# Eight small changes at the two ends of a fused attention and expert kernel

### Which function is being tuned?

```python
# attention: B 2, H 8, S 768, D 64; lam is one decay for each head
for b in range(nb):                       # blocks of 64 positions
    intra = einsum('bhic,bhjc->bhij', qb, kb) * Dmask      # lam ** (i - j), i >= j
    intra = einsum('bhij,bhjd->bhid', intra, vb)
    inter = einsum('bhid,bhde->bhie', qb * lam_pow, kv_state)
    out[:, :, sl] = intra + inter
    kv_state = lam_block * kv_state + einsum('bhsd,bhse->bhde', kb_dec, vb)
# dense layers: 1536 tokens, 512 -> 2048 -> 512
h = x @ w_in
x = maximum(0.01 * h, h) @ w_out
# experts: 512 -> 1024 -> 512, one of 8 for each token
logits = x @ w_gate + modality_bias[modality_id]
e_idx = argmax(logits)
out[mask] = gate_w * (maximum(x[mask] @ w1[e], 0) @ w2[e])
```

### What was edited?

- Two scans (a running product) on VectorE make the first 64 powers of each parity of heads, and one doubling makes the rest; before, seven doublings did. lam gets a tile of its own.
- The first chunk's values take the four even heads after the first half of its products and the four odd heads after the second.
- The third update (chunk 2) goes to two banks of PSUM, and the state is added in two halves, each with a semaphore; the next chunk's state part starts after the first half.
- The fifth scores wait for the third state where they waited for the fourth; VectorE makes the fourth state after the low part of chunk 3.
- VectorE's order in the head: the products of chunk 1 come before the low part of chunk 0, and those of the later chunks are moved likewise.
- SyncE's loads of chunks 1 to 4 and of the first weights wait for an earlier load than before.
- The second set of nine `warm` matmuls is gone; the last one has six where it had five.
- The third narrow piece at the end goes to VectorE, in a bank of its own, and its matmuls come first; ScalarE's other two wait for the narrow matmuls only.

```diff
@@ -30,7 +30,8 @@
 WSEM = 4
 WLOAD = 64
 ORDER = (0, 1, 4, 5, 2, 3, 6, 7)
-WARM = (6, 9, 5)
+BY_PARITY = (0, 4, 2, 6, 1, 5, 3, 7)
+WARM = (6, 6)
 E = 8
 FE = 1024
 FC2 = FE // P
@@ -52,6 +53,7 @@
 WIDE = DM - NARROW
 PLACES = 4 * MIX
 PWW = 264
+FIRST = 64
 QR = 32
 QS = P // QR
 BG = BLK // QR
@@ -118,6 +120,7 @@
         state = place("state", [P, PAIRS, D], F32)
         state_dec = place("state_dec", [P, PAIRS, D], F32)
         pw = place("pw", [PAIRS, PWW, 2], F32)
+        lam_p = place("lam_p", [PAIRS, 2], F32)
         of_pair = place("of_pair", [PAIRS, PAIRS, D], F32)
         fill = place("fill", [P, (SLOTS + PAD) // P, 2], I32)
         zrow = place("zrow", [1, DM], F32)
@@ -278,6 +281,8 @@
 
             if isinstance(n, int) and n == LEAD - 1:
                 return psum[:, score_bank(n), 0:PAIRS * D]
+            if isinstance(n, int) and n == LEAD - 2:
+                return psum[:, score_bank(n):score_bank(n) + 2, 0:2 * D]
             at = out_bank(n) + 1 if isinstance(n, int) else 7
             return psum[:, at, 2 * P:2 * P + PAIRS * D]
 
@@ -296,7 +301,7 @@
         MIX_H = (MISC, HB[0], HB[1])
         MIX_T = (HB[2], MISC, HB[0])
 
-        MIX_Y = HB[1]
+        MIX_Y = (HB[1], HB[1], HB[2])
 
         def logit_bank(t):
             return bank(ACC + 1 if t == BLOCKS - 1 else T_PS)
@@ -319,6 +324,8 @@
         s_kd = sem("k_decayed")
         s_sd = sem("state_decayed")
         s_st = sem("state_ready")
+        s_up_half = sem("third_update_half_done")
+        s_st_half = sem("third_state_half_ready")
         s_o = sem("attn_out_done")
         s_up = sem("state_update_done")
         s_xh = sem("x_hi_ready")
@@ -426,7 +433,7 @@
             def load_kv(n, slot):
                 sp.dma_start(kv_of(slot).rearrange("p a b -> p (a b)"), attn_kv[n]).then_inc(s_kv[slot], 16)
 
-            sp.dma_start(pw[:, P + 1, :], lam.rearrange("(p t) -> p t", t=2)).then_inc(s_in, 16)
+            sp.dma_start(lam_p[:], lam.rearrange("(p t) -> p t", t=2)).then_inc(s_in, 16)
             load_qk(0, 0)
             load_kv(0, 0)
 
@@ -436,16 +443,15 @@
             sp.dma_start(decay_mask[:].rearrange("p a i t -> p a (i t)"),
                          bass.AP(tensor=pow_d.tensor, offset=2, ap=[[2, P], [2 * PWW, PAIRS], [1, 2 * P]])).then_inc(s_mask, 16)
             load_qk(1, 1)
-            sp.wait_ge(s_mask, 16)
             load_kv(1, 1)
             load_qk(2, 2)
+            sp.wait_ge(s_mask, 16)
+            load_kv(2, 2)
             sp.wait_ge(s_qk[1], 16)
-            load_kv(2, 2)
+            load_qk(3, 3)
             sp.wait_ge(s_kv[1], 16)
-            load_qk(3, 3)
+            load_kv(3, 3)
             sp.wait_ge(s_qk[2], 16)
-            load_kv(3, 3)
-            sp.wait_ge(s_kv[2], 16)
 
             def next_qk(n, u, done):
                 sp.wait_ge(s_sc, 2 * done + 2)
@@ -484,16 +490,17 @@
                 dense_out(f, r)
 
             dense_in(0, s_wi0)
+            sp.wait_ge(s_kv[2], 16)
+            next_qk(LEAD, 0, 0)
             sp.wait_ge(s_qk[3], 16)
-            next_qk(LEAD, 0, 0)
+            dense_out(0, 0)
             sp.wait_ge(s_kv[3], 16)
-            dense_out(0, 0)
+            dense_slice(1, 1, None)
             sp.wait_ge(s_wi0, WLOAD - 16)
-            dense_slice(1, 1, None)
-            sp.wait_ge(s_qk[0], 32)
             for u in range(2):
                 if u == 0:
                     next_kv(LEAD, 0, 0)
+                    sp.wait_ge(s_qk[0], 32)
                 else:
                     next_chunk(LEAD + u, u, u)
                 for f in (2 * u + 2, 2 * u + 3):
@@ -830,7 +837,7 @@
             act.wait_ge(s_wi0, WLOAD - 16)
             act.sem_inc(s_wd[0], WLOAD - 16)
             split_in(0, 0, 0, False)
-            attn(LEAD - 2, out_bank(LEAD - 2), shared=True)
+            attn(LEAD - 2, out_bank(LEAD - 2))
             attn(LEAD - 1, out_bank(LEAD - 1))
             act.wait_ge(s_wd[0], WLOAD)
             split_out(0, 0, 0, False)
@@ -996,9 +1003,9 @@
                 act.wait_ge(s_mht, q + 1)
                 nc.scalar.activation(hT_m[:, q, :], bank(MIX_T[q])[:, 0:2 * P], ACT.Relu).then_inc(s_mr, 1)
             act.wait_ge(s_mg, MIX)
-            act.wait_ge(s_md, 2 * MIX)
-            for q in range(MIX):
-                nc.scalar.activation(y_m[q * MR:(q + 1) * MR, WIDE:], bank(MIX_Y)[MX:, q * NARROW:(q + 1) * NARROW], ACT.Copy,
+            act.wait_ge(s_md, MIX)
+            for q in range(MIX - 1):
+                nc.scalar.activation(y_m[q * MR:(q + 1) * MR, WIDE:], bank(MIX_Y[q])[MX:, q * NARROW:(q + 1) * NARROW], ACT.Copy,
                                      scale=gate_m[MX:, q:q + 1]).then_inc(s_my, 1)
 
 
@@ -1012,8 +1019,13 @@
             nc.vector.memset(pw[:, 2 * P + 1:, :], 0.0).then_inc(s_rt, 1)
             nc.vector.memset(seen[:], 0.0).then_inc(s_rt, 1)
             dve.wait_ge(s_in, 16)
-            step = 1
-            count = 4
+            dve.wait_ge(s_rt, 4)
+            for side in range(2):
+                nc.vector.tensor_tensor_scan(pw[:, P + 1:P + 1 + FIRST, side], lam_p[:, side:side + 1].broadcast_to([PAIRS, FIRST]),
+                                             pw[:, P:P + 1, side].broadcast_to([PAIRS, FIRST]), 1.0, ALU.mult, ALU.mult
+                                             ).then_inc(s_rt, 1)
+            step = FIRST
+            count = 6
             while step < P:
                 dve.wait_ge(s_rt, count)
                 nc.vector.tensor_tensor(pw[:, P + 1 + step:P + 1 + 2 * step, :], pw[:, P + 1:P + 1 + step, :],
@@ -1036,21 +1048,35 @@
                                             bank(b + half).rearrange("p (h i) -> p h i", h=4),
                                             decay_mask[:, :, :, half], ALU.mult).then_inc(s_pr, 1)
 
-            def finish(n, b, sb_, first=False, reset=False, last=False):
-
-                if not last:
-                    dve.wait_ge(s_up, n + 3)
-                    dve.wait_ge(s_sd, n + 1)
+            def new_state(n, sb_, first=False, reset=False):
+                dve.wait_ge(s_up, n + 3)
+                dve.wait_ge(s_sd, n + 1)
                 if reset:
                     nc.vector.memset(state[:], 0.0).then_inc(s_st, 1)
                 elif first:
                     nc.vector.tensor_copy(state[:].rearrange("p a b -> p (a b)"), sb_).then_inc(s_st, 1)
-                elif not last:
+                else:
                     nc.vector.tensor_tensor(state[:].rearrange("p a b -> p (a b)"), sb_,
                                             state_dec[:].rearrange("p a b -> p (a b)"), ALU.add).then_inc(s_st, 1)
+
+            def state_by_halves(n):
+
+                dve.wait_ge(s_sd, n + 1)
+                for half, (done, ready) in enumerate(((s_up_half, s_st_half), (s_up, s_st))):
+                    dve.wait_ge(done, n + 3 if half else 1)
+                    nc.vector.tensor_tensor(state[:, half::2, :], state_of(n)[:, half, :].rearrange("p (a b) -> p a b", a=2),
+                                            state_dec[:, half::2, :], ALU.add).then_inc(ready, 1)
+
+            def chunk_lo(n, b):
                 dve.wait_ge(s_xh, n + 1)
                 nc.vector.tensor_tensor(by_halves(x_rows(n, 1)), out_of(b), by_halves(x_rows(n, 0)).bitcast(F32),
                                         ALU.subtract).then_inc(s_xl, 1)
+
+            def finish(n, b, sb_, reset=False, last=False):
+
+                if not last:
+                    new_state(n, sb_, reset=reset)
+                chunk_lo(n, b)
 
             for e in range(E):
                 nc.vector.memset(e_down[:, e:e + 1], float(E - e))
@@ -1063,12 +1089,17 @@
             last.then_inc(s_rt, 1)
             SETUP += 1
             scale(0, 0, score_bank(0), masks=True)
-            finish(0, out_bank(0), state_of(0), first=True)
+            new_state(0, state_of(0), first=True)
             scale(1, 1, score_bank(1))
-            for n in range(1, LEAD):
-                if n + 1 < LEAD:
-                    scale(n + 1, (n + 1) % 2, score_bank(n + 1))
-                finish(n, out_bank(n), state_of(n))
+            chunk_lo(0, out_bank(0))
+            scale(2, 0, score_bank(2))
+            new_state(1, state_of(1))
+            chunk_lo(1, out_bank(1))
+            scale(3, 1, score_bank(3))
+            state_by_halves(2)
+            chunk_lo(2, out_bank(2))
+            chunk_lo(3, out_bank(3))
+            new_state(3, state_of(3))
 
             def leaky(n, r):
                 dve.wait_ge(s_hc, n + 1)
@@ -1394,6 +1425,10 @@
             dve.wait_ge(s_mids, 16 * MIX)
             for q in range(MIX):
                 nc.vector.tensor_copy(gate_m[MX:, q:q + 1], ids_m[q * MR:(q + 1) * MR, 1:2].bitcast(F32)).then_inc(s_mg, 1)
+            dve.wait_ge(s_mg, MIX)
+            dve.wait_ge(s_md, 1)
+            nc.vector.tensor_scalar(y_m[(MIX - 1) * MR:MX, WIDE:], bank(MIX_Y[MIX - 1])[MX:, (MIX - 1) * NARROW:MIX * NARROW],
```

(42 more changed lines are left out.)

### What did one profiled run look like?

One profiled execution on the slowest core, in us unless ns is written; L12 is line 12 of the kernel. 1 busy time (PEld: TensorE's weight loads), 2 busy tenths in 40 slices (PEclk: granted clock), 3 DMA queues, 4 the chain that ended last, 5 costly groups with the idle time before them and its releaser, 6 DMA issues.

```text
span 481.9 us, 8808 instructions
## 1 busy us (share of the span) xinstructions
PE 470.6 (98%) x3116; PEld 392.1 (81%) x3117; DVE 192.2 (40%) x419; ACT 168.6 (35%) x289; POOL 207.2 (43%) x213
## 2 busy tenths in 40 slices
PE   7899999999999999999999999999999999999995
PEld 4678788878777888887788888879999999999964
DVE  3543433333344822222454246676631356131212
ACT  1253333333445343444544455562110253010011
POOL 5776646446424446644444567623112235030102
PEclk9999999999999999999999999999999999999999
DMA  6897444452003090000390000123115878811101
GB/s 210 296 292 251 135 136 131 129 174 55 1 2 87 0 336 12 0 0 0 87 351 1 1 1 1 44 54 80 27 62 195 276 273 257 284 51 36 45 2 44
DMA packets 31725, 53.20 MB, mean 110 GB/s; under 512 B 8859, under 2 KB 19739, under 8 KB 31696
## 3 DMA queue, kind: packets, MB, share of 16 engines
q1 hardware_dynamic: 26352, 45.77, 29.8%
q0 software_dynamic: 2624, 7.03, 4.4%
q10 hardware_dynamic: 2720, 0.02, 0.3%
HBM read 46.40 MB, written 6.61 MB: 110 GB/s over the span
## 4 chain that ended last, share of the span: by engine, by line
PE 94%; DVE 2%; DMA 1%; issue 1%; ACT 1%; POOL 0%; ACTq 0%; DVEq 0%; POOLq 0%
PE psum L1498 10%; PE psum L1506 9%; PE psum L1500 9%; PE psum L1499 9%; PE psum L1507 9%; PE psum L1508 9%; PE psum L1575 5%; PE psum L1576 5%; PE psum L1577 5%; PE psum L1591 5%; PE psum L1593 5%; PE psum L1592 5%; PE psum L1442 3%; PE psum L1416 2%; PE psum L1435 1%; PE psum L1705 1%
## 5 line engine op out<-in xcount | busy, mean ns | idle before, releaser
L647 POOL TENSOR_TENSOR wi_lo<-wd_raw,wi_hi 128x512 fp32r<-128x512 f32 x48 | 62.1, 1294 | 128.9 <-ACT wi_hi L821 128.7
L1498 PE MATMUL psum<-xT,wi_lo 128*128 128x512 f32 x192 | 76.7, 399 | 0.0
L1506 PE MATMUL psum<-act_lo,wo_hi 128*128 128x512 f32 x192 | 75.5, 393 | 0.4 <-DVE act_lo L1078 0.4
L1500 PE MATMUL psum<-xT,wi_hi 128*128 128x512 f32 x192 | 74.9, 390 | 0.0
L1508 PE MATMUL psum<-act_hi,wo_hi 128*128 128x512 f32 x192 | 74.8, 389 | 0.0
L1499 PE MATMUL psum<-xT,wi_hi 128*128 128x512 f32 x192 | 74.8, 389 | 0.0
L1507 PE MATMUL psum<-act_hi,wo_lo 128*128 128x512 f32 x192 | 74.7, 389 | 0.0
L1075 DVE SCALAR_TENSOR_TENSOR act_f<-psum,act_f 128x512 f32<-128x512 f32 x48 | 33.1, 689 | 89.9 <-ACT act_f L842 89.6
L652 POOL TENSOR_TENSOR wo_lo<-wd_raw,wo_hi 128x512 fp32r<-128x512 f32 x48 | 62.0, 1291 | 4.1 <-ACT wo_hi L826 4.1
L842 ACT ACTIVATE act_f<-psum 128x512 f32<-128x512 f32 x48 | 28.6, 597 | 89.9 <-PE psum L1500 89.9
L1575 PE MATMUL psum<-xe_lo,we_hi 128*128 128x256 f32 x192 | 54.5, 284 | 0.0
(11 more groups left out here) (213 smaller groups left out, 739.6 us busy)
## 6 DMA issues: line engine op xcount, KB each, us to landing
we_raw<-w_exp SPq DMA_DIRECT2D x40, 512.0 KB, 4.9
qk_in<-attn_qk SPq DMA_DIRECT2D x10, 512.0 KB, 3.9
kv_in<-attn_kv SPq DMA_DIRECT2D x10, 512.0 KB, 3.5
wd_raw<-w_dense SPq DMA_DIRECT2D x16, 256.0 KB, 3.1
x_d<-x_r SPq DMA_DIRECT2D x12, 256.0 KB, 3.8
wd_raw<-w_dense SPq DMA_DIRECT2D x16, 128.0 KB, 2.8
wd_raw<-w_dense SPq DMA_DIRECT2D x32, 64.0 KB, 2.8
qk_more<-attn_qk SPq DMA_DIRECT2D x2, 512.0 KB, 5.1
```

The source lines that it names most:

```text
L647: nc.gpsimd.tensor_tensor(wi_lo[:, r, :], dense_raw(f, 0), wi_hi[:, r, :].bitcast(F32), ALU.subtract).then_inc(s_wil, 1)
L1498: nc.tensor.matmul(h, w_lo, hi, start=(c == 0), stop=False)
L1500: mm = nc.tensor.matmul(h, w_hi, hi, start=False, stop=(c == DC - 1))
L1506: nc.tensor.matmul(bank(ACC + c), hi, act_lo[:, r, :], start=first, stop=False)
```

### How long did it take before?

| what | value |
|---|---|
| time, median of 3 | 485.29 us (483.65 to 485.43) |
| the profiled execution, its own time | 483.56 us |
| its span in the profile | 481.9 us |
| TensorE busy | 470.6 us (98%) |
| VectorE, ScalarE, GpSimd busy | 192.2, 168.6, 207.2 us |
| TensorE idle before its first matmul | 2.17 us |
| granted TensorE clock, 27 to 33 us | 1.00 |
| DMA rate from 4.9 to 8 us | 133 GB/s |
| DMA rate from 12 to 14 us | 371 GB/s |
| first matmul of the dense layers begins | 26.72 us |

### Did it help?

The edit saved 0.6% of the run time.

| what | before | after |
|---|---|---|
| time, median of 6 | 485.01 us (483.65 to 486.01) | 481.73 us (480.93 to 482.64) |
| ratio | | 0.994, 95% interval 0.9923 to 0.9957 |
| the profiled execution, and its span | 483.56, 481.9 us | 481.97, 480.3 us |
| first dense matmul begins | 26.72 us | 24.09 us |
| first layer-2 matmul begins | 32.68 us | 30.85 us |

The change makes the kernel 0.6% faster, by 3.28 us (the interval of the ratio allows 2.1 to 3.7 us). The two profiled executions lie closer together, 1.6 us, and the table shows why single traces have to be read with care: 2.6 us won at the first dense matmul are 1.8 us at the start of layer 2 and 1.0 us at the wide piece near the end.

The account below looks back on a forecast made before the run. TensorE was taken to set the pace between head and tail, so savings of 3.4 us in the head and 0.6 us in the tail, together 4.0 us, took 485.3 to 481.3 us, range 479.4 to 483.6.

Parts of the forecast that it names:

- The loads: Head, before scores whose q and k were issued late: earlier loads remove TensorE's idle time, 1.29 us.
- the powers: Head: two scans and one doubling save 0.8 us of 1.50 us; 0.3 us counted at the mask.
- The head's terms: First 27 us, attention on four chunks: savings at mask, products, low part, loads, third update and fifth scores.
- what the head saves reaches the end: Between head and tail TensorE sets the pace and is hardly ever idle, so head savings should reach the end.
- Beginning the first chunk's values after half of its products: Head: TensorE begins after one half of the 1.29 us of products instead of both, 0.5 us.
- VectorE making the second chunk's products before the low part of the first: Head: the products stood behind a low part of 0.69 us; 0.4 us counted, as TensorE has other work.
- Adding the third state in two halves: Head: half the state is added while TensorE makes the other half, 0.4 of the 0.73 us wait.
- Freeing the fifth scores from the fourth state: Head: the fifth scores no longer wait for the fourth state, 0.57 us.
- The end: Last 2 us: with two narrow pieces left on ScalarE, VectorE's wide piece ends last, at 477.28 not 477.86: 0.6 us.
- The strongest way to a slower time: Extra loads delay mask or first dense weights, 2 us each, and idle TensorE loses full clock; held unlikely, slower 0.04.
- idling of 1.29 us cost no clock: Head: TensorE's earlier idling of 1.29 us lost no clock, a reason for holding the slower way unlikely.
- The 488 us: Whole kernel: time if both load delays cost 2 us and TensorE loses its full clock for a while.

Follow-up runs that it names:

- a later version: Changed kernel with GpSimd scaling chunk 4's q earlier and SyncE issuing the second slice of dense weights earlier: 480.82 us; with nine warm matmuls back too, 481.39 us.

### Why was the prediction right, and where its terms were off?

The forecast was 4.0 us saved, 481.3 us; measured were 3.28 us and 481.73 us, within the range. The main cause of the gain is the order of the loads: with SyncE's old order put back alone the kernel took 483.47 us, and the new order alone in the old kernel took 483.00 us beside 484.65. That is about 1.7 of the 3.3 us (1.45 us if the second is taken by its ratio). In the first 27 us TensorE idled 1.29 us for q and k of the fourth chunk; with the loads issued earlier it does not, in either kernel.

That the total came so near is in part luck. The loads gave more than was counted, the powers nothing, and an unforeseen wait took up to 0.8 us. The head's terms also add up to 3.46 us, not the 3.4 that were written. Term by term:

- That what the head saves reaches the end held in the main. From the first layer-2 matmul to the first matmul of the experts' second layer it is 304.3 us in all 14 traces within 0.1 us. Up to there nothing takes a gain back.
- The loads were put at 1.29 us, from the idle time. By the medians they gave that and 0.2 to 0.4 us more. With the old order put back a second wait of 0.90 us appeared, for the third chunk's q and k: once the head is faster, the old loads are late twice.
- Making the powers by two scans on VectorE was put at 0.3 us, and the step that failed is that an earlier store makes an earlier mask. VectorE saved 0.74 us, but the store of the powers then took 2.34 to 2.63 us and no longer 1.69; the mask was asked for 0.1 us sooner and its products began at 9.94 us instead of 9.86. With the seven doublings back alone the kernel took 482.09 us, not told apart from 481.73. Nothing of this term was seen. The loads of the first chunk are the likely reason: DMA moved 360 to 416 GB/s from 3.2 to 5.2 us in both traces and nearly nothing from 5.6 to 6.4 us, and the store landed at 5.7 to 6.0 us however early it was issued. No run moved those loads.
- Beginning the first chunk's values after half of its products (the even heads) was put at 0.5 us. Where TensorE is free the first values then begin 0.6 us sooner after the products' start (0.84 us against 1.44). In the changed kernel's own trace TensorE was not free. It was busy without a break from 2.16 us, yet its clock stood at 1.2 GHz until 11.6 us, and the six warm matmuls in front of the values ran at 0.43 us apiece. With this piece taken out alone the kernel took 481.42 us, not more, so its worth for the whole kernel is not shown.
- VectorE making the second chunk's products before the low part of the first was put at 0.4 us. From that chunk's scores to its values it took 2.78 us, where it was 3.29: 0.5 us. No run tried this piece, or the next, alone.
- Adding the third state in two halves was put at 0.4 us and gave 0.29: the wait went from 0.73 to 0.44 us, and it is 0.44 us in 11 of the 12 traces with the halves.
- Freeing the fifth scores from the fourth state was put at 0.57 us; with that wait put back the kernel took 482.52 us and the idle time of 0.57 us was back.
- The end, with one of three narrow pieces moved from ScalarE to VectorE, was put at 0.6 us and gave 0.57 from the wide piece to the store. With the old end put back alone this stretch was as long as before and the kernel took 482.83 us.
- Not foreseen was a cost of up to 0.8 us: VectorE's first low part after layer 1 (act_lo) took 1.50 us where it took 0.72, while GpSimd scaled k (k_dec), and TensorE idled 1.0 us behind it. With GpSimd's work moved away it took 0.69 us. The Trainium skill, "SBUF — State Buffer", section "SBUF: two separate sides", says that a VectorE instruction with two inputs in SBUF and a GpSimd instruction that reads SBUF share a pair of ports, that the first to start holds it to its end, and that the other is blocked. The trace agrees: act_lo started 0.11 us after k_dec and ended 0.55 us after it, and then GpSimd's scaling of the state, begun during act_lo, took 1.08 us and not 0.62. Over the eight traces with GpSimd's order unchanged, act_lo ended 0.54 to 0.55 us after the scaling that it began beside in seven, and met none in the eighth, where it took 0.69 us: what it costs is the rest of that scaling, and so hangs on a few tenths of a microsecond in the head. Moving GpSimd's work did not lower the time of the kernel, though (481.70 us).

By stretches the trace of the changed kernel is 2.63 us ahead at the first dense matmul, loses 0.80 us at act_lo, gains 0.57 us at the end, and loses 0.40 us to an idle time before the experts' down matmuls at 382 us and 0.37 us in the last stretch. The last was there too in the old kernel with only its loads changed, so it belongs to the execution. Without these two the traces are 2.4 us apart; the medians say 3.3, and some of the traces with an early clock are further ahead (first dense matmul at 23.76 us). The rest is within what single executions differ by.

The strongest way to a slower time, a crowded queue and a TensorE that loses its clock, did occur in part. With the new order of loads alone in the old kernel the mask's products began 0.7 us later than before, at 10.55 us; in the other traces they began at 9.86 and 9.94 us with the old order and between 9.88 and 10.42 us with the new one. Up to half a microsecond may be the loads' cost, but single executions differ by as much. And in two of nine traces without the nine warm matmuls that the change takes out TensorE idled 2.2 to 2.3 us for the mask and its clock fell back to 1.2 GHz from 11.9 to 15.3 us; the scores of the second chunk then took 2.08 instead of 1.16 us. The forecast argued that idling of 1.29 us cost no clock, but taking the nine matmuls out had made the idling longer than that. Putting them back in did not lower the median (482.39 us against 481.73, and 481.39 against 480.82 us in a later version). What the clock costs in the mean stays open: it would take many traces of one kernel. The 488 us that the forecast named for this way do not follow from its terms: two costs of 2 us use up the gain and give 485.3 us, and the rest was never priced.

### What carries over to other kernels?

An idle time that the profile puts down to "issue", in front of an instruction that reads a freshly loaded tile, is worth looking up in the queue: here such a wait stood behind about half of the gain, and it was had by moving a few waits. A shorter chain ahead of a DMA can give nothing: here the store was issued 0.74 us earlier and landed at the same time. After each gain in a start-up phase look who meets whom anew, VectorE and GpSimd above all, and judge changes of under 1 us by several traces of each kernel.

### What did the runs show of the hardware?

- TensorE's clock can stay at 1.2 GHz through 9.3 us of unbroken work: between 2.16 and 11.4 us the changed kernel ran six warm matmuls on all rows of the array, 16 matmuls on 64 rows, 16 on 4 rows and six warm ones again. Over 14 traces the rise came between 5.0 and 14.5 us; it came by 7.3 us in all five that had nine more warm matmuls between the first scores and the powers, and in seven of the nine that had not. The Trainium skill, "TensorE: Matmul & The Clock Gate", section "What's actually happening", says that the point of the rise varies from run to run, by half a microsecond. It does vary, but these traces, whose work ahead of the rise is nearly the same, spread over 9.5 us, and the measurement decides.
- An idle time of 2.26 us in front of the first values was followed by a fall of the clock 1.1 us after work had begun again, and so was one of 2.23 us in another trace. Idle times of 1.85, 2.01 and 2.18 us at the same place in other traces were not.
- A store of 8 KB took 1.69 to 1.93 us from issue to landing when issued near 4.08 us, and 2.34 to 2.63 us when issued near 3.34 us, behind 1 MB of loads: it landed between 5.7 and 6.0 us either way.
- VectorE's act_lo and a scaling on GpSimd, both reading and writing SBUF, hold each other up: act_lo, 0.69 us by itself, ended 0.54 to 0.55 us after the scaling that it had begun beside in seven traces (up to 1.50 us in all), and the scaling of k behind it took 1.49 to 1.50 us instead of 1.05 in the three traces in which act_lo had come first.
